# Fourteen of layer 2's thirty-two weight-sum half-units made beside attention, in free columns of x

## What was changed

Fourteen half-units, not four, are made beside attention, in the blocks 18, 20, ..., 30 and 34, 36, ..., 46. Those of the blocks 18, 22, 26 and 30 still use the last columns of x; the others use the 512 columns of x that belong to the chunk in work, whose values have been split into x_hi and x_lo and whose results aren't written yet. The copies of the early half-units go from GpSimd to ScalarE and the subtractions to VectorE, both at the end of the block's work. The read is issued at half 2n - 2, the additions stand at half 2n - 1, copies and subtractions in block n, and the stores at half 2n + 1. Eighteen half-units are left for after attention, one in each 1.75 halves; before, they went one in each 1.5 and the last ones one in each 3.

```diff
--- before.py
+++ after.py
@@ -25,8 +25,9 @@
 OPENS = ("11", "22", "31")
 TAKEN = ("u2", "11", "u3", "22", "21", "12")
 AFTER = {"u2": 1, "11": 2, "u3": 3, "22": 4, "21": 5, "12": 6}
-EARLY_PREP = 4
-LAST_PREP = 25
+EARLY_BLOCKS = (18, 20, 22, 24, 26, 28, 30, 34, 36, 38, 40, 42, 44, 46)
+EARLY_PREP = len(EARLY_BLOCKS)
+LAST_COLUMNS, CHUNK_COLUMNS = 4, 5
 
 
 
@@ -171,8 +172,8 @@
         load_v = [sem("load_v_a"), sem("load_v_b")]
         load_omega = sem("load_omega")
         load_w = [sem(f"load_w{i}") for i in range(W_SLOTS)]
-        load_prep = [sem(f"load_prep{i}") for i in range(5)]
-        stored_prep = [sem(f"stored_prep{i}") for i in range(5)]
+        load_prep = [sem(f"load_prep{i}") for i in range(6)]
+        stored_prep = [sem(f"stored_prep{i}") for i in range(6)]
         prep_added = sem("prep_added")
         prep_high = sem("prep_high")
         prep_low = sem("prep_low")
@@ -438,29 +439,39 @@
 
         def prep_half(u):
 
-            v = u - EARLY_PREP
-            return 30 + 8 * u if v < 0 else 6 * J + v * 3 // 2 if u < LAST_PREP else 8 * J + 3 * (u - LAST_PREP)
-
-        def preps_at(half, early, late_by):
-
-            return [u for u in range(PREPS) if half == prep_half(u) + (early if u < EARLY_PREP else late_by + 2 * (u >= LAST_PREP and late_by > 2))]
+            return 6 * J + (u - EARLY_PREP) * 7 // 4
 
         def late_preps_at(half, late_by):
 
-            return [u for u in preps_at(half, late_by, late_by) if u >= EARLY_PREP]
+            return [u for u in range(EARLY_PREP, PREPS) if half == prep_half(u) + late_by]
+
+        def early_preps_at(half, after_block):
+
+            return [u for u, n in enumerate(EARLY_BLOCKS) if half == 2 * n + after_block]
 
         def stage_of(u):
 
-            return (u - EARLY_PREP) % 4 if u >= EARLY_PREP else 4
+            if u >= EARLY_PREP:
+                return (u - EARLY_PREP) % 4
+            return LAST_COLUMNS if EARLY_BLOCKS[u] % 4 == 2 and EARLY_BLOCKS[u] < 2 * J else CHUNK_COLUMNS
 
         def uses_of(u):
 
-            return u + 1 if u < EARLY_PREP else (u - EARLY_PREP) // 4 + 1
+            return sum(1 for v in range(u + 1) if stage_of(v) == stage_of(u))
+
+        def uses_before(n, place):
+
+            return sum(1 for v in range(EARLY_PREP) if stage_of(v) == place and EARLY_BLOCKS[v] < n)
+
+        def uses_in_all(place):
+
+            return sum(1 for v in range(PREPS) if stage_of(v) == place)
 
         def stage(u):
 
             if u < EARLY_PREP:
-                raw, sums, high, sums_high = (x_at(k, TOKENS - S, 512) for k in range(KC))
+                token = TOKENS - S if stage_of(u) == LAST_COLUMNS else STARTS[EARLY_BLOCKS[u] // J]
+                raw, sums, high, sums_high = (x_at(k, token, 512) for k in range(KC))
             else:
                 x = late[stage_of(u)]
                 raw, sums, high, sums_high = x[:, 0:512], x[:, 512:1024], x[:, 1024:1408], x[:, 1408:1920]
@@ -642,8 +653,12 @@
             cols(LEAD, KK)
             def load_raw(u):
                 s = stage_of(u)
-                if u == 0:
+                if s == LAST_COLUMNS:
                     sp.wait_ge(w_ready, ITEMS)
+                elif s == CHUNK_COLUMNS:
+                    chunk = EARLY_BLOCKS[u] // J
+                    sp.wait_ge(x_hi_ready, x_highs_to(chunk, KC - 1))
+                    sp.wait_ge(x_ready, x_highs_to(chunk, KC - 1))
                 elif u == EARLY_PREP:
                     sp.wait_ge(x_written, 2 * PAIRS)
                 if uses_of(u) > 1:
@@ -690,9 +705,9 @@
                 j = g // 2 + EARLY_J + 2
                 if g % 2 == 0 and j < J:
                     weights(j)
-                for u in preps_at(g, 4, 5):
+                for u in early_preps_at(g, 1) + late_preps_at(g, 5):
                     store_combos(u)
-                for u in preps_at(g, 0, 0):
+                for u in early_preps_at(g, -2) + late_preps_at(g, 0):
                     load_raw(u)
                 if g % 2 == 0:
                     for i in range(RING):
@@ -795,19 +810,6 @@
                 pool.wait_ge(prep_added, 4 * u + 3)
                 nc.gpsimd.tensor_tensor(s4, second, s2, ALU.subtract).then_inc(prep_added, 1)
 
-            def early_combos(u):
-                raw, sums_u, high, sums_high = stage(u)
-                nc.gpsimd.tensor_copy(high, raw[:, 0:3 * P]).then_inc(prep_high, 1)
-                pool.wait_ge(prep_added, 4 * u + 4)
-                nc.gpsimd.tensor_copy(sums_high, sums_u).then_inc(prep_high, 1)
-
-            def early_lows(u):
-                raw, sums_u, high, sums_high = stage(u)
-                pool.wait_ge(prep_high, 2 * u + 1)
-                nc.gpsimd.tensor_tensor(raw[:, 0:3 * P].bitcast(F32R), raw[:, 0:3 * P], high.bitcast(F32), ALU.subtract).then_inc(prep_low, 1)
-                pool.wait_ge(prep_high, 2 * u + 2)
-                nc.gpsimd.tensor_tensor(sums_u.bitcast(F32R), sums_u, sums_high.bitcast(F32), ALU.subtract).then_inc(prep_low, 1)
-
             def x_first_sums():
 
                 pool.wait_ge(hid_done, LAST1)
@@ -840,11 +842,8 @@
                 a = at_slot(g, 7)
                 if a is not None and a + 2 < PAIRS:
                     square_rows(a + 2, KQ)
-                for u in preps_at(g, 2, 2):
+                for u in early_preps_at(g, -1) + late_preps_at(g, 2):
                     prepare(u)
-                    if u < EARLY_PREP:
-                        early_combos(u)
-                        early_lows(u)
                 if g == 2 * (LAST1 + 11):
                     x_first_sums()
             x_second_sum()
@@ -1225,7 +1224,7 @@
                 bank, d = head_bank(a, half, h), den_of(a, half)
                 act.wait_ge(nd_done, 4 * a + 2 * half + h + 1)
                 if a == PAIRS - PPB and half == 0 and h == 0:
-                    act.wait_ge(stored_prep[4], 64 * EARLY_PREP)
+                    act.wait_ge(stored_prep[LAST_COLUMNS], 64 * uses_in_all(LAST_COLUMNS))
                 nc.scalar.activation(x_at(k, token, HALF, h * D, (h + 1) * D), bank[h * D:(h + 1) * D, 0:HALF], ACT.Copy)
                 nc.scalar.activation(d[h * D:(h + 1) * D, :], bank[(1 - h) * D:(2 - h) * D, 0:HALF], ACT.Copy,
                                      bias=EPS).then_inc(den_ready, 1)
@@ -1272,9 +1271,11 @@
                 t, token = SIZES[c], STARTS[c]
                 if c == CHUNKS - 1:
                     act.wait_ge(acc_done, (c + 1) * (KC - 1))
-                    act.wait_ge(stored_prep[3], 64 * uses_of(PREPS - 1))
+                    act.wait_ge(stored_prep[3], 64 * uses_in_all(3))
                     nc.scalar.activation(rows_1[:, 0:WIDE], acc[0][:], ACT.Copy, scale=1.0 / 6.0).then_inc(evac_act, 2)
                     return
+                if uses_before((c + 1) * J, CHUNK_COLUMNS) > 0:
+                    act.wait_ge(stored_prep[CHUNK_COLUMNS], 64 * uses_before((c + 1) * J, CHUNK_COLUMNS))
                 for m in range(0, KC, 2):
                     act.wait_ge(acc_done, c * (KC - 1) + m + 1)
                     nc.scalar.activation(x_at(m, token, t), acc[m][:, 0:t], ACT.Copy, scale=1.0 / 6.0).then_inc(evac_act, 1)
@@ -1333,8 +1334,8 @@
                     if c == 0 and q == 0:
                         act.wait_ge(rows_turned, 2)
                     if c == 0:
-                        for u in range(PREPS - 3, PREPS):
-                            act.wait_ge(stored_prep[stage_of(u)], 64 * uses_of(u))
+                        for place in range(3):
+                            act.wait_ge(stored_prep[place], 64 * uses_in_all(place))
                 elif name == "31":
                     act.wait_ge(t1_ready, c * GROUPS2 + q + 1)
                 elif name in ("22", "33", "24"):
@@ -1440,6 +1441,9 @@
                 for a, what in now:
                     if what == "cross" and not meets_chunk(a):
                         moves(a, 1)
+                for u in early_preps_at(2 * n, 0):
+                    high_plain(u)
+                    high_sums(u)
                 if n - LAST1 - 12 in (0, 1):
                     x_high(0, n - LAST1 - 12)
             for c in range(SUPERS):
@@ -1660,9 +1664,11 @@
                 t, token = SIZES[c], STARTS[c]
                 if c == CHUNKS - 1:
                     dve.wait_ge(out_done, (c + 1) * J)
-                    dve.wait_ge(stored_prep[3], 64 * uses_of(PREPS - 1))
+                    dve.wait_ge(stored_prep[3], 64 * uses_in_all(3))
                     nc.vector.tensor_scalar(rows_1[:, WIDE:2 * WIDE], acc[1][:], 1.0 / 6.0, None, ALU.mult).then_inc(evac_dve, 2)
                     return
+                if uses_before((c + 1) * J, CHUNK_COLUMNS) > 0:
+                    dve.wait_ge(stored_prep[CHUNK_COLUMNS], 64 * uses_before((c + 1) * J, CHUNK_COLUMNS))
                 for m in range(1, KC, 2):
                     if m < KC - 1:
                         dve.wait_ge(acc_done, c * (KC - 1) + m + 1)
@@ -1876,6 +1882,9 @@
                     evacuate(n // J - 1)
```

(3 more changed lines are left out.)

## The computation

```python
def phi(x):                                    # q and k, 4 batches x 8 heads x 576 tokens x 64
    h = einsum('bhsd,md->bhsm', x, omega) - sum(x * x, -1) / 2
    return exp(h - max(h, -1)) / sqrt(m)       # m = 128
kv, z = einsum('bhsm,bhsd->bhmd', k_p, v), sum(k_p, axis=2)
x = einsum('bhsm,bhmd->bhsd', q_p, kv) / (einsum('bhsm,bhm->bhs', q_p, z)[..., None] + 1e-06)

x = x.transpose(0, 2, 1, 3).reshape(2304, 512)
h = x @ w_in;   x = (h * clip(h + 3, 0, 6) / 6) @ w_out          # layer 1
h = x @ w_in2;  out = (h * sigmoid(1.702 * h)) @ w_out2          # layer 2
```

## The kernel as it stood

| what | value |
|---|---|
| median of 3 runs | 884.31 us (883.67 to 886.02) |
| profiled execution, span | 887.9 us |
| TensorE busy | 872.6 us, 98% |
| VectorE busy | 619.8 us, 70% |
| ScalarE busy | 423.0 us, 48% |
| GpSimd busy | 219.4 us, 25% |
| DMA busy share, 100 to 350 us | 0.36 to 0.51 |
| DMA busy share, 450 to 500 us | 0.96 |

### One profiled run, no edit

The page is one execution under the profiler, slowest core; times in us unless marked ns, Lnnn a source line. Parts: engine busy times, 40 slices in busy tenths (PEclk is TensorE's granted clock), DMA queues, the critical chain, the costliest instruction groups (busy, mean ns, idle before and its releaser), DMA issues.

```text
span 887.9 us, 13928 instructions
## 1 busy us (share of the span) xinstructions
PE 872.6 (98%) x5029; PEld 789.1 (89%) x5029; DVE 619.8 (70%) x951; ACT 423.0 (48%) x866; POOL 219.4 (25%) x300
## 2 busy tenths in 40 slices
PE   9999999999999999999998989999999999999998
PEld 8988788888887888888887879999999999999998
DVE  6867776867668765665555467888747898477773
ACT  6866565654545454544444444335423355233432
POOL 2856655235433220032453340000000000000000
PEclk9999999999999999999999999999999999999999
DMA  8635554354544333117999996778897777887771
GB/s 265 187 100 147 137 163 93 83 116 107 136 108 86 67 76 68 28 48 225 296 271 283 308 287 210 255 263 255 278 301 258 252 264 258 292 272 253 256 261 70
DMA packets 186323, 170.53 MB, mean 192 GB/s; under 512 B 87824, under 2 KB 148368, under 8 KB 186256
## 3 DMA queue, kind: packets, MB, share of 16 engines
q1 hardware_dynamic: 164832, 167.00, 62.2%
q10 hardware_dynamic: 21424, 2.65, 2.0%
HBM read 128.52 MB, written 34.08 MB: 183 GB/s over the span
## 4 chain that ended last, share of the span: by engine, by line
PE 86%; DVE 5%; DMA 4%; SPq 2%; issue 1%; ACT 1%; ACTq 1%; POOL 1%; DVEq 0%; POOLq 0%
PE acc L1043 9%; PE acc L1044 9%; PE acc L1045 9%; PE acc L1101 6%; PE acc L1109 5%; PE acc L1108 5%; PE hid L1008 5%; PE hid L984 5%; PE hid L1009 5%; PE att L1043 4%; PE att L1044 4%; PE att L1045 4%; PE att L923 3%; PE att L886 3%; DMA stage<-w_raw 2%; DMA combos<-stage 1%
## 5 line engine op out<-in xcount | busy, mean ns | idle before, releaser
L1101 PE MATMUL acc<-g_hi,w_out_hi 128*128 128x512 f32 x256 | 101.1, 395 | 1.5 <-DVE g_lo L1657 1.5
L1008 PE MATMUL hid<-x_hi,w_in_hi 128*128 128x512 f32 (+1 forms) x252 | 98.1, 389 | 0.5 <-DVE R L1652 0.5
L1109 PE MATMUL acc<-g_hi,w_out_lo 128*128 128x512 f32 x252 | 98.2, 390 | 0.0
L1108 PE MATMUL acc<-g_lo,w_out_hi 128*128 128x512 f32 x252 | 98.1, 389 | 0.0
L984 PE MATMUL hid<-x_lo,w_in_hi 128*128 128x512 f32 (+1 forms) x252 | 95.5, 379 | 0.0
L1009 PE MATMUL hid<-x_hi,w_in_lo 128*128 128x512 f32 (+1 forms) x252 | 95.3, 378 | 0.0
L1344 ACT ACTIVATE g<-G 128x768 fp32r<-128x768 f32 x72 | 61.0, 848 | 70.7 <-PE acc L1045 38.1
L1652 DVE SCALAR_TENSOR_TENSOR R<-R,hid 128x512 f32<-128x512 f32 (+1 forms) x63 | 40.9, 649 | 65.0 <-ACT R L1263 65.0
L1700 DVE TENSOR_TENSOR g<-G,g 128x768 fp32r<-128x768 f32 x72 | 68.1, 955 | 24.8 <-ACT g L1344 24.8
L1263 ACT ACTIVATE R<-hid 128x512 f32<-128x512 f32 (+1 forms) x63 | 36.1, 573 | 94.5 <-PE hid L984 82.2
L1043 PE MATMUL acc<-xhi,ring_hi 128*128 128x384 f32 x192 | 64.2, 335 | 0.3 <-DVE G L1709 0.3
(11 more groups left out here) (278 smaller groups left out, 2261.8 us busy)
## 6 DMA issues: line engine op xcount, KB each, us to landing
ring_hi<-combos SPq DMA_DIRECT2D x134, 512.0 KB, 4.3
ring_lo<-combos SPq DMA_DIRECT2D x34, 512.0 KB, 4.2
combos<-stage SPq DMA_DIRECT2D x56, 256.0 KB, 3.6
combos<-stage SPq DMA_DIRECT2D x56, 192.0 KB, 3.5
stage<-w_raw SPq DMA_DIRECT2D x28, 256.0 KB, 3.3
out_t<-X SPq DMA_DIRECT2D x12, 384.0 KB, 5.7
X<-w_in SPq DMA_DIRECT2D x16, 256.0 KB, 3.0
X<-w_out SPq DMA_DIRECT2D x16, 256.0 KB, 3.2
```

Of the source, the lines that this page charges most:

```text
L1008: nc.tensor.matmul(bank, w_hi[0][:, at], x_hi[:, k, x0:x0 + t], start=(k == 0), stop=False)
L1101: nc.tensor.matmul(bank, w_hi[1][:, at], g_hi[:, g, 0:t], start=(s == 0), stop=False)
L1108: nc.tensor.matmul(bank, w_hi[1][:, at], g_lo[:, g, 0:t], start=False, stop=False)
L1109: last = nc.tensor.matmul(bank, w_lo[1][:, at], g_hi[:, g, 0:t], start=False, stop=(s == J - 1))
```

## On the chip

Slower: a run takes 3.8% more time than it did.

The kernel takes 918.1 us (917.5 to 920.0) against 885.0 us (883.7 to 886.0) measured beside it: 1.0378 of the time before, 95% interval 1.0362 to 1.0393. The forecast had the direction; the time lies 4 us above the range.

What follows compares the result with a forecast made beforehand. TensorE bounds the kernel in both places where the change acts: 884.3 us, plus 27 for six late-read waits beside attention, minus 7 regained at layer 1's end, gives 904.3; predicted 904 us, range 890 to 914.

Steps and rivals of the forecast that it cites:

- The main cause: Blocks beside attention: six of fourteen half-units' reads stand behind SyncE's ten block moves; 4.5 us of TensorE waiting each, 27 us.
- The chain of times: Block 20: read issued at 196.35 us, sums end about 202.3, gate starts about 202.9 instead of 196.62, 6.3 us late.
- an allowance that no row gave: Blocks beside attention: quicker sums and some catching up leave 4.5 us of TensorE waiting per late read.
- the sum: Whole kernel: 884.3 us, plus 27 for six waits beside attention, minus 7 at layer 1's end, gives 904.3 us.
- The gain at the end: End of layer 1: TensorE's waits for VectorE of 4.2 and 3.0 us, nearly all 7.2 us expected back.
- The late sums: End of layer 1: eighteen half-units left, one per 1.75 half-blocks, over before the narrow last chunk.
- The other eight reads should be ready in time: Beside attention: the eight early half-units' reads in slots without block moves should be ready in time; no cost counted.
- Engine work itself costs little: Early half-units beside attention: their engine work fills idle time and costs little; no figure given.
- The rival that the two engines have lead enough: Beside attention: ScalarE and VectorE lead keeps each late read under 0.5 us, 3 in all; about 880 us; faster: 0.11.
- the low features: Behind block 21's gate: they ended at 200.86 us, move as far as the gate; TensorE wanted them within about 1 us.

## Review

### Why the forecast was right in direction and short in size

**The main cause, forecast and shown.** Six of the fourteen early half-units have their read issued behind SyncE's ten block moves of a head pair. Their copies and subtractions stand in the queues of ScalarE and VectorE ahead of the next block's gate, the activation that the block's output product needs. After the change ScalarE waited six times for such a read (20.8 us in all), VectorE six times for the sums (40.7 us), and TensorE six times for the state behind them (21.5 us). The two chunks of layer 1 that hold the early half-units took 260.9 us after the change and 224.7 before, 36.3 us more. With the reads issued before the moves, and nothing else altered, they took 237.7 us and the kernel 896.1 in place of 918.1; with GpSimd making the copies and subtractions, so that only it waited, 233.2 and 890.0 us. With these six half-units left for later, the two chunks took 227.7 us.

**The chain of times was right to about 1 us.** The forecast laid the trace of before end to end: read issued at 196.4, sums done at 202.3, gate at 202.9 us. After the change the read was issued at 196.49, the sums were done at 201.2 (200.74 + 0.47) and the gate came at 201.78. GpSimd's four additions took 1.8 us here, not the 2.9 within the 5.9 us that the forecast used; it had allowed for quicker sums. TensorE's wait was forecast at 4.5 us, six times, 27 us; it came six times, 2.5 to 4.5 us long, 21.5 us together. The number of waits and their reason were thus right; the 4.5 us, reached from 6.3 by an allowance that no row gave, were 0.9 us too long in the mean.

**The step that failed: the sum counted the waits and not what TensorE's clock loses behind them.** It put 27 us as the whole price. After the waits the granted clock was 0.90, 0.97, 0.97 and 0.93 in four windows of 50 us where it had been 1.00: 23 us at 1.2 GHz in place of 2.4, or 11.5 us of lost work. Waits and clock make 32 to 33 of the 36.3 us that the two chunks lost, so the price was 36 and not 27 us. The trace of before could have warned: its one 10 us window with a 3.0 us wait, 480 to 490 us, shows a granted clock of 0.83, so 3.4 us at half speed and 1.7 us lost. At that price six stops would have come to 27 + 10 = 37 us, and the sum to about 914. With 14 spare matmuls in each wait the clock stayed at 1.00 and the kernel took 913.7 us: that part is real, but only 4 to 7 us came back, less than the 11.5 of the sum. Measured parts added up, 885.0 + 36.3 - 6.1, give 915.2 us; the 2.9 us up to 918.1 are the difference between the profiled executions and the medians, and no part of the kernel can be named for them.

**The gain at the end was right in size, as far as one execution of each shows.** Forecast were 7 us; from the end of the second of these chunks to the end the kernel took 489.9 us, not 496.0: 6.1 us, known to 2 or 3 us. The two waits of before (4.2 and 3.0 us) are gone, and a new stop of 2.4 and 1.2 us stands where the last chunk begins, with the clock at 0.66 from 515 to 520 us behind it. The late sums were to be over before that chunk; the subtractions of the last ones still ran in it, up to 518.3 us. The gain hangs on how many half-units are left: with 24 in place of 18 the same stretch took 501.4 us, 11.5 us of it in two waits for g_lo behind late sums.

**"The other eight reads should be ready in time" held for the change as made.** No wait of ScalarE or VectorE in it belongs to them, and with these eight alone the chunks cost 3.0 us. It stopped holding once the six were mended: with the reads first, four of the eight made VectorE wait, 5.9 us together. Behind the longest, 2.15 us, stands a read that had to wait for the stores of the unit before it in the same columns.

**"Engine work itself costs little" was too light.** With the reads issued first, 13.0 us stayed in the chunks; giving the copies and subtractions to GpSimd as well took off 6.9 of them. Some 7 us is thus the price of the places of that work and its leftover waits in the two queues. With both altered, at 887.2 us, the kernel is level with the one before: 6.2 us of loss in the chunks stand against 7.3 us of gain after them (488.7 against 496.0), both known to 2 or 3 us. Of the 6.2 us, 3.6 are waits of TensorE (4.9 us against 1.3 before the change); what causes them stays open.

The rival that the two engines have lead enough, with 880 us, fell. What TensorE waited for was the low part of the state, not the low features that the forecast named; both stand behind the gate. In the trace of before that part was done at 200.07 us, 1.1 us ahead of TensorE's need (start us, us, operation):

```profile
199.79 0.28 DVE L1539 TENSOR_TENSOR state_lo<-att,state_hi 128x128 fp32r<-128x128 f32 x1
201.19 0.29 PE L966 MATMUL att<-q_hi,state_hi 128*128 128x288 f32 x1
```

After the change it was done at 204.66 us, 4.6 us later, and TensorE stood still for 3.4 us: the delay less the lead.

### What to carry to other kernels

Where work is moved into free time of an engine that others wait for, look not at its length but at the latest of its inputs: a copy of 0.5 us that waits 3 us for a read holds back everything behind it in program order, and the queue that issues the read (here ten moves in front of it) decides that. The same late input costs far less on an engine for which nobody waits: 890.0 us in place of 918.1. Price each stop of TensorE above its own length, since its clock may fall behind it: here 21.5 us of waits went with some 11 us of lost work.

### What the runs showed of the hardware that was not expected

TensorE was stopped for 3.4 us at 204.71 us, and matmuls of 512 columns behind it began 0.43 us apart (206.74, 207.17, 207.60), later 0.23 us apart (208.71, 208.94): 1.2 and then 2.4 GHz. Work that nobody needs, in place of the stop, kept the clock up and made the kernel 4.4 us faster.

VectorE's subtractions of two operands in SBUF stretch while GpSimd adds. In the kernel after the change four of x_lo with 256 columns took 3.90 us together, the longest 2.04 us, and a subtraction of 512 columns took 2.29 us beside GpSimd's additions of 768, against 0.68 us some microseconds later (start us, us, operation, of VectorE and then GpSimd):

```profile
508.80 3.90 DVE L1649 TENSOR_TENSOR x_lo<-X,x_hi 128x256 fp32r<-128x256 f32 x4
512.62 2.29 DVE L1688 TENSOR_TENSOR stage<-stage 128x512 fp32r<-128x512 f32 x1
...
516.24 0.68 DVE L1688 TENSOR_TENSOR stage<-stage 128x512 fp32r<-128x512 f32 x1
```

```profile
510.42 2.00 POOL L819 TENSOR_TENSOR x_sum<-X 128x768 f32<-128x768 f32 x1
512.50 1.87 POOL L821 TENSOR_TENSOR X<-X 128x768 f32<-128x768 f32 x1
```

The stretched subtraction ends 0.5 us after the GpSimd addition beside it, as though it had waited for it. The stretching itself is not new: in the trace of before, beside the same two additions, such subtractions took 2.12 and 2.00 us against 0.56 and 0.69 a little earlier. New is what stands behind them, TensorE's stop at the start of the last chunk (1.2 us for x_lo and 2.4 us for g_lo); no run took the additions away, so how much of the stop is theirs is not shown. GpSimd's side may stretch too: its four additions for block 20 took 2.7 us before the change (199.37 to 202.05), while VectorE worked, and 1.8 us after it, while VectorE stood still. The Trainium skill (GPSIMD Engine Reference, Specifications) states that GpSimd shares its SBUF interfaces with VectorE and contends with VectorE's instructions that have two inputs in SBUF; these rows agree with it.
